# Group sums of k and q for twelve attention units: from one VectorE reduction to three GpSimd additions

## The diff under test

The group sums of the whole units (8 to 19) move from VectorE to GpSimd. VectorE summed four neighbouring columns of 1216 in one reduction to 304. GpSimd adds the first and second column, then the third, then the fourth, each time into the same 304 columns. The item D of these units stands 2.4 groups ahead of S instead of 1.5 (2.1 for unit 11, and 1.95 for unit 9). For unit 8 that is 11.4, between the items W of chunk 7 and chunk 8. TensorE waits for a new semaphore. Units 0 to 7 stay on VectorE.

```diff
-            put(s_at - {4: 4.0, 7: 1.95, 9: 2.1}.get(u, 1.5), ("D", u + 2))
+            put(s_at - ({4: 4.0}.get(u, 1.5) if u + 2 < WHOLE0 else 2.4), ("D", u + 2))
...
+            def whole_group_sums(u):
+                p = u - PAIRS
+                pool.wait_ge(kq_loaded[p % PAIRS], 16 * (p // PAIRS + 1))
+
+                pool.wait_ge(att_done, JOB["sg1", p] + 1)
+                src = kq_of(p)[:, 0:FACTOR * KQ_SUM].rearrange("p (a f) -> p a f", f=FACTOR)
+                total = kq_sum[:, p % PAIRS, :]
+                nc.gpsimd.tensor_tensor(total, src[:, :, 0], src[:, :, 1], ALU.add).then_inc(whole_sums_part, 1)
+                pool.wait_ge(whole_sums_part, 2 * (u - WHOLE0) + 1)
+                nc.gpsimd.tensor_tensor(total, total, src[:, :, 2], ALU.add).then_inc(whole_sums_part, 1)
+                pool.wait_ge(whole_sums_part, 2 * (u - WHOLE0) + 2)
+                nc.gpsimd.tensor_tensor(total, total, src[:, :, 3], ALU.add).then_inc(whole_sums_ready, 1)
...
+                elif item[0] == "D" and item[1] >= WHOLE0:
+                    whole_group_sums(item[1])
...
             def pooled_scores(u):
-                pe.wait_ge(sums_ready, u + 1)
+                pe.wait_ge(*((sums_ready, u + 1) if part != WHOLE else (whole_sums_ready, u - WHOLE0 + 1)))
...
             def group_sums(u):
-                if part == WHOLE:
-
-                    dve.wait_ge(att_done, JOB["sg1", p] + 1)
-                lo, hi = {WHOLE: (0, KQ_SUM), FRONT: (0, q_end), BACK: (q_end, 2 * SD)}[part]
+                lo, hi = {FRONT: (0, q_end), BACK: (q_end, 2 * SD)}[part]
...
-                if item[0] == "D":
+                if item[0] == "D" and item[1] < WHOLE0:
                     group_sums(item[1])
```

More of the change, by code:

```diff
@@ L633, in build @@
         sums_ready = sem("sums_ready")
+        whole_sums_part = sem("whole_sums_part")
+        whole_sums_ready = sem("whole_sums_ready")
         masked = sem("masked")
```

## The computation

```python
def _attn_ref(q, k, v):                    # q, k, v: (4, 8, 576, 64) f32
    factor = 4; Sd = S // factor; scale = 1.0 / np.sqrt(D)
    q_d = q.reshape(B, H, Sd, factor, D).mean(axis=3)
    k_d = k.reshape(B, H, Sd, factor, D).mean(axis=3)
    v_d = v.reshape(B, H, Sd, factor, D).mean(axis=3)
    out_up = np.repeat(sm_attn(q_d, k_d, v_d), factor, axis=2)
    mask = np.abs(pos[:, None] - pos[None, :]) < factor
    scores = np.where(mask, scale * q @ k.T, -1e9)
    out_local = softmax(scores) @ v
    return out_up + out_local
# x = the result as (2304, 512)
h = np.maximum(np.maximum(x @ w1, x @ w2), x @ w3)   # (512, 768) each
x = h @ w_out
h = x @ w_in                                         # (512, 2048)
return np.maximum(0.01 * h, h) @ w_out2
```

## Baseline

| what | value |
| --- | --- |
| time, median of 3 runs | 746.99 us (746.78 to 748.67) |
| the profiled execution's own time | 746.66 us |
| its span in the profile | 744.6 us |
| TensorE matmul busy | 726.4 us (98%) |
| VectorE busy | 568.1 us (76%) |
| ScalarE busy | 378.9 us (51%) |
| GpSimd busy | 327.8 us (44%) |
| granted TensorE clock | 0.996 |
| chain that ended last | TensorE 82%, VectorE 8%, DMA 3%, GpSimd 2% |

### Its profile

One profiled execution on the slowest core, in us unless ns is written; L12 is line 12 of the kernel. 1 busy time (PEld: TensorE's weight loads), 2 busy tenths in 40 slices (PEclk: granted clock), 3 DMA queues, 4 the chain that ended last, 5 costly groups with the idle time before them and its releaser, 6 DMA issues.

```text
span 744.6 us, 14948 instructions
## 1 busy us (share of the span) xinstructions
PE 726.4 (98%) x5724; PEld 690.7 (93%) x5724; DVE 568.1 (76%) x848; ACT 378.9 (51%) x868; POOL 327.8 (44%) x361
## 2 busy tenths in 40 slices
PE   8999999999999999999999999999999999999995
PEld 7898989988888889999999999998999999999995
DVE  6877878878766673766859899999777799776666
ACT  4675654655545423443565655664534564454440
POOL 3886334445426543431355466365222445242235
PEclk9999999999999999999999999999999999999998
DMA  8552537688566333212685877589876777867722
GB/s 299 183 196 89 166 92 230 191 254 231 180 196 183 119 95 114 69 57 85 209 324 219 351 279 303 233 358 332 341 271 216 259 266 248 300 248 269 273 101 85
DMA packets 81909, 158.50 MB, mean 213 GB/s; under 512 B 7824, under 2 KB 68240, under 8 KB 75696
## 3 DMA queue, kind: packets, MB, share of 16 engines
q1 hardware_dynamic: 81840, 157.57, 60.4%
HBM read 118.75 MB, written 38.80 MB: 212 GB/s over the span
## 4 chain that ended last, share of the span: by engine, by line
PE 82%; DVE 8%; DMA 3%; issue 3%; POOL 2%; ACT 2%; SPq 0%; DVEq 0%; ACTq 0%; POOLq 0%
PE mlp_ps L1407 10%; PE mlp_ps L1409 9%; PE mlp_ps L1408 9%; PE mlp_ps L1559 7%; PE mlp_ps L1560 7%; PE mlp_ps L1561 7%; PE att_ps L1595 4%; PE att_ps L1596 4%; PE att_ps L1597 4%; PE mlp_ps L1595 3%; PE mlp_ps L1596 3%; PE mlp_ps L1597 3%; PE att_ps L1479 2%; PE att_ps L1480 2%; PE att_ps L1481 2%
## 5 line engine op out<-in xcount | busy, mean ns | idle before, releaser
L1407 PE MATMUL mlp_ps<-x_hi,wa_lo 128*128 128x288 f32 (+1 forms) x288 | 100.9, 350 | 0.1
L1409 PE MATMUL mlp_ps<-x_hi,wa_hi 128*128 128x288 f32 (+1 forms) x288 | 97.2, 338 | 0.0
L1408 PE MATMUL mlp_ps<-x_lo,wa_hi 128*128 128x288 f32 (+1 forms) x288 | 97.2, 337 | 0.0
L2224 DVE TENSOR_TENSOR h_last_b<-wa_raw,h_last_a 128x384 fp32r<-128x384 f32 x72 | 74.1, 1044 | 1.4 <-ACT h_last_a L1882 0.5
L1595 PE MATMUL att_ps<-h_last_a,wa_hi 128*128 128x384 f32 x192 | 64.8, 337 | 2.8 <-DVE wa_raw L2236 2.2
L1597 PE MATMUL att_ps<-h_last_a,wa_hi 128*128 128x384 f32 x192 | 64.5, 336 | 0.0
L1596 PE MATMUL att_ps<-h_last_b,wa_hi 128*128 128x384 f32 x192 | 64.4, 335 | 0.0
L1167 POOL TENSOR_TENSOR wa_raw<-wo_raw 128x384 f32<-128x384 f32 x12 | 12.3, 1021 | 107.0 <-ACT wo_raw L1873 107.0
L1882 ACT ACTIVATE h_last_a<-wa_raw 128x384 fp32r<-128x384 f32 x96 | 48.6, 520 | 20.9 <-POOL wa_raw L1173 10.1
L1407 PEld LDWEIGHTS mlp_ps<-x_hi,wa_lo 128*128 128x128 f32 x288 | 54.0, 188 | 5.6 <-DVE x_raw L2045 0.3
L1409 PEld LDWEIGHTS mlp_ps<-x_hi,wa_hi 128*128 128x128 f32 x288 | 54.1, 188 | 4.3
(11 more groups left out here) (251 smaller groups left out, 2339.4 us busy)
## 6 DMA issues: line engine op xcount, KB each, us to landing
wa_hi<-w_scratch SPq DMA_DIRECT2D x24, 1792.0 KB, 9.0
u_even<-u_scratch SPq DMA_DIRECT2D x8, 1792.0 KB, 7.3
u_odd<-u_scratch SPq DMA_DIRECT2D x8, 1792.0 KB, 7.3
kq_in<-in_kq_whole SPq DMA_DIRECT2D x12, 608.0 KB, 5.1
w_scratch<-piece_hi SPq DMA_DIRECT2D x16, 448.0 KB, 3.6
w_scratch<-piece_lo SPq DMA_DIRECT2D x16, 448.0 KB, 4.4
u_scratch<-u_even SPq DMA_DIRECT2D x4, 1792.0 KB, 8.4
u_scratch<-u_odd SPq DMA_DIRECT2D x4, 1792.0 KB, 9.6
```

Source lines behind the costliest of these rows:

```text
L1407: nc.tensor.matmul(ps, wlo, xhi, start=(n == 0), stop=False)
L1408: nc.tensor.matmul(ps, whi, xlo, start=False, stop=False)
L1409: last = nc.tensor.matmul(ps, whi, xhi, start=False, stop=(n == len(pairs) - 1))
L2224: nc.vector.tensor_tensor(g_tile(1, quad, n), g_source(quad, n), g_tile(0, quad, n).bitcast(F32), ALU.subtract).then_inc(g_split, 1)
```

## Timing with the edit

Run time went up by 0.64%.

The changed kernel takes 752.83 us (median of 5 runs, 751.02 to 753.35), the kernel before on the same chip 747.28 us (746.78 to 748.67). The ratio is 1.0064, 95% interval 1.0046 to 1.0083: slower, by 3.4 to 6.2 us.

What follows compares the result with a forecast made beforehand. The prediction took TensorE to bound this phase. It added 4.2 us of standstill at unit 8 and removed 2.4 us of waits, so 1.8 us longer: 748.8 us, between 746.4 and 751.2.

Steps and rivals of the forecast that it cites:

- The wait at unit 8: Unit 8's scores: GpSimd's sums come at about 63.5 us, TensorE begins at 59.23, so it stands still about 4.2 us.
- The gain on VectorE: Without VectorE's reduction two TensorE waits nearly vanish: at most 2.6 us gained, 2.4 taken; the other ten reductions give nothing.
- two places: VectorE's reduction at 91 us, ahead of TensorE's 1.2 us wait, and at 117 us, ahead of its 1.4 us wait.
- Interference: Later units: idle stretches of GpSimd between its items hold the three additions, about 3.2 us; no cost to VectorE counted.
- What was given back: After unit 8: TensorE's standstill of about 4.2 us is only partly given back later, by the two waits.
- The strongest way to the other side: At unit 8's stall VectorE and ScalarE catch up; about 1.5 us remains against 2.4 gained, kernel takes 746.0 us.

Runs made afterwards that it cites:

- the second execution of the changed kernel: The changed kernel run once more without further edits, beside the other kernels on one chip: 751.66 us against 747.52 for the kernel before, ratio 1.0062.

## Looking back

### Why the prediction was wrong

The change makes the kernel 0.64% slower (752.83 us against 747.28; again 751.66 against 747.52) because of a single unit. GpSimd comes to the sums of unit 8, the first whole unit, behind a backlog of weight preparation. TensorE, which bounds the kernel, waits 3.9 us for them and then works for 3.4 us at half clock in one traced execution and 5.2 us in the other. With unit 8's sums put back on VectorE and the other eleven left on GpSimd, the kernel took 747.24 us, the time of the kernel before. A wait of 3.4 us at this place in the otherwise unchanged kernel made it 751.25 us.

The prediction said 748.8 us, 746.4 to 751.2, most likely within 0.3%. Its sum was 4.2 us of wait less 2.4 us of gain, 1.8 us longer; measured were 5.55 and 4.14 us. So it had the direction and the main term, and came out 2.3 to 3.8 us too low. The step that failed is the gain of 2.4 us, half of which was not there; that is 1.2 us of the gap. Beside it, two costs were put at nothing: GpSimd's interference with VectorE and the lower clock. By its terms:

- **The wait at unit 8 (right).** It put GpSimd's start at about 60.3 us and the sums at 63.5 us, behind four of the six subtractions of weights, and the wait at 4.2 us. Measured: start 60.95 us, scores at 63.83 us, wait 3.88 us. The additions were cheaper than thought, 2.8 us instead of 3.2. (Taken in proportion to the columns, its row of 0.99 us for 256 would have given 3.5 us.)
- **The gain on VectorE (mis-sized: 2.4 us, measured 1.2).** It counted two places at which the chain of waits passes through VectorE's reduction. The first was real: the wait of 1.2 us at unit 11 went. The second was not. With VectorE doing almost no sums and nobody else doing them, TensorE's wait of 1.4 us for h_lo, a result of VectorE, was 1.5 us, VectorE waited 1.08 us for TensorE where the reduction had stood, and the kernel took 746.21 us against 747.14. The reduction had ended just when TensorE's next group was ready, and so was named in the chain. This is the step that failed: a chain says what ended last, not what would have ended next to last.
- **Interference (left out: about 0.3 to 0.7 us).** The prediction took GpSimd's later additions to be free, because they fall into GpSimd's idle stretches. They were not free for VectorE: beside the additions for unit 13 its shift of unit 12 took 1.51 us instead of 0.83, and the wait for h_lo grew to 1.7 us. In the changed kernel this cost 0.33 and 0.36 us, with unit 8 back on VectorE 0.66 us. With unit 13's additions also held back behind the shift it was 0, and the kernel took 746.13 us against 747.14.
- **The clock (left out: 0.8 and 1.5 us up to the next unit).** Nothing in the prediction allowed for it. In the changed kernel the granted clock fell to 0.50 (1.2 GHz) in the pause or right behind it, and was back at 1.00 only at 67 us in one execution and 69 us in the other. The changed kernel with TensorE's gap filled by useless products kept the clock at 1.00, and its delay went from 4.04 to 3.99 us up to the next unit; without the filling it went from 3.99 to 4.73 us in one execution and from 3.95 to 5.43 us in the other. In the otherwise unchanged kernel a wait of 3.4 us cost 1.1 us more up to there than a delay of the same size filled with work.
- **What was given back (at most 0.4 us).** The kernel before has a wait of TensorE of 0.5 us for x_raw, a result of VectorE, at 67 us, which the prediction did not count. In the two kernels that only delay TensorE there at full clock it vanished, and the delay shrank by 0.41 and 0.43 us up to the next unit. In the changed kernel with the gap filled the delay shrank by only 0.05 us: a wait of 0.39 us for x_raw stayed, behind a shift of VectorE that took 1.10 instead of 0.83 us beside GpSimd's late weights.

The corrected sum, with the second execution of the changed kernel: 3.99 (wait) + 0.79 (clock) - 0.05 (given back) - 0.95 (unit 11, after small losses at units 9 and 10) + 0.36 (interference at unit 13) = 4.1 us. The terms are read from the delays of that trace, split between clock and giving back by the kernel with the gap filled, so that they add up says little. The check lies in the end: TensorE starts the scores of the last unit 4.17 us later than in the kernel before, and the medians differ by 4.1 us. In the first execution the clock's term is 1.5 us and the delay 4.66 us; that execution took 751.15 us, 3.9 us above the median of the kernel before. The median difference of 5.55 us comes from three longer executions (752.83 to 753.35 us) that are not traced, so what made them longer stays open. A ring of DMA, GpSimd and ScalarE through the later weights stands in the chain ahead of waits of TensorE in late executions of other kernels; no traced execution of the changed kernel has such a wait.

What the clock is worth in the final time stays open as well. With the gap filled by work and the clock at 1.00 the changed kernel took 751.36 us, 0.3 us less than without: at unit 13 it was 0.82 us ahead, and at the last unit nothing was left of that. And in the otherwise unchanged kernel 3.6 us of useless work at full clock cost 4.1 us, no less than the 3.7 us of the wait alone.

The strongest way to the other side was said to be that VectorE and ScalarE catch up in the stall, so that only 1.5 us of it remain. The kernel before with a wait alone rules this out: 3.5 us of delay at unit 8 were 4.2 us at the last unit. TensorE is busy nearly all the time behind this place, so a delay there has almost nowhere to go.

### What to carry to other kernels

When work moves to an engine with low average load, look for the one place where that engine is behind, and count the wait there at full size; with unit 8's sums 5.8 groups ahead of its scores, earlier within the same backlog, the wait for them went, but waits for the weights and for VectorE came, and 1.7 us of loss were left (ratio 1.0028, 1.0016 to 1.0039). Before a chain's step is counted as a gain, look at what the next instruction on that engine would wait for without it. Here one unit of twelve was clearly worth moving: with unit 11 alone on GpSimd the kernel took 745.81 us against 747.30, ratio 0.9978 (0.9969 to 0.9987).

### What the runs showed of the hardware

- In the traced executions pauses of TensorE of 3.4 to 3.9 us brought its clock to 1.2 GHz, and one of 2.6 us left it at 2.4 GHz. The fall can come after TensorE has started again: in the second execution of the changed kernel the scores start at 63.45 us and the granted clock is still 0.85 between 63 and 64 us; with the wait alone they start at 63.16 us, and the clock is 1.00 until 64 us and 0.63 in the microsecond behind it. How long the low clock outlasted the pause differed between executions of the same code, to 67 us or to 69 us, and with it the cost up to the next unit (0.8 or 1.5 us).
- VectorE's shift, an addition of two tensors in SBUF, took 1.51 us beside GpSimd's additions and 0.82 us without them. In the changed kernel the third addition ended at 120.18 us, and the shift, begun at 119.35 us, ended 0.68 us later: as if it had stood still until then, rather than gone slowly. VectorE's addition of the mask ahead of this shift, which has one operand in PSUM, took 0.82 us in both kernels, although GpSimd's first addition lay beside it. Where GpSimd's instruction came second, it was the one held: the second addition for unit 12, begun at 106.23 us just behind a shift (106.14 us, 0.82 us long), took 1.60 us instead of 1.00. By the Trainium skill, "SBUF — State Buffer", section "Who interferes with whom", a VectorE instruction with two SBUF inputs contends with a GpSimd instruction that reads SBUF, the shared ports are an exclusive lock, and the order of issue decides who is blocked; the trace agrees in both orders.
- GpSimd's addition of two strided columns into a third tile (0.71 us) was shorter than that with its own result as an input (0.97 us), all with 304 columns.
